# Two adjoining expert stages: where the last ranks, the next row transposes and the last output stand

## What was changed

Four edits. (1) In stage C the ranks of stage B's last tile are issued on TensorE at the end of early tile 1, not after the first layer of early tile 2; in stage B the table is made at the end of VectorE's early tile 1, not within it. (2) In early tile 2 of both stages the transpose of the next rows stands between the two halves of that tile's own second layer, and ScalarE's part of it stands ahead of the squares. (3) SyncE's wait for all scattered rows moves from ahead of the listed tiles into the step of each expert, after the store of the next pad rows. (4) The last tile of stage C puts its second layer into bank 7 of PSUM, and doesn't wait for the output of the tile before it.

```diff
@@ -1131,6 +1131,7 @@
                     if plan:
                         sp.wait_ge(z["fill"], sp.snap(padded, min_val=0, max_val=16 * E))
                         pad(k + 1)
+                    before_me(sp)
 
                 if route:
                     sp.wait_ge(early_ready, 1)
@@ -1141,7 +1142,6 @@
                 early_tiles(sp, cnt, early_tile)
                 sp.wait_ge(table_ready, m + 1)
                 pad(0)
-                before_me(sp)
                 g, _x = tile_loops(sp, cnt, tile, new_expert)
                 if not route:
                     sp.wait_ge(z["kept"], 16 * g)
@@ -1293,10 +1293,10 @@
                     if between:
                         between()
                     h_high(g, 1)
+                    if late_rows:
+                        xs_high(g + 1)
                     if at_end:
                         at_end()
-                    if late_rows:
-                        xs_high(g + 1)
 
                 def last_routing(e):
 
@@ -1338,19 +1338,21 @@
                                 start=(c == 0 and n == 0), stop=(c == KC - 1 and n == 2))
                     i.then_inc(z["mm1"], 1)
 
-                def mm2(t, x, cs):
+                def mm2(t, x, cs, bank=5):
+
                     if cs[0] == 0:
 
                         pe.wait_ge(z["hs_lo"], 2 * t + 1)
                         pe.wait_ge(w_lo[2], split_count(x, 2))
-                        pe.wait_ge(z["y"], t)
+                        if bank == 5:
+                            pe.wait_ge(z["y"], t)
                     else:
                         pe.wait_ge(z["hs_lo"], 2 * t + 2)
                         pe.wait_ge(w_lo[3], split_count(x, 3))
                     for c in cs:
                         for n, (a, w) in enumerate(PARTS):
                             i = nc.tensor.matmul(
-                                ps[:, 5, :], hs[:, a, c, :],
+                                ps[:, bank, :], hs[:, a, c, :],
                                 wts[:, bass.ds(x & 1, 1), w, KC * F + c * D:KC * F + (c + 1) * D
                                     ].rearrange("p o n -> p (o n)"),
                                 start=(c == 0 and n == 0), stop=(c == FC - 1 and n == 2))
@@ -1395,16 +1397,16 @@
                 lag2 = [lagging(pe, 2) for _ in range(2)] if route else None
                 lag3 = lagging(pe, 3) if route else None
 
-                def second_layer(g, x1, part):
+                def second_layer(g, x1, part, bank=5):
                     cs = range(FC // 2) if part == 0 else range(FC // 2, FC)
-                    lag1[part](g, lambda t: mm2(t, x1, cs))
+                    lag1[part](g, lambda t: mm2(t, x1, cs, bank))
 
                 def routing(g):
-                    return ((lambda: lag3(g, ranks)), (lambda: lag2[0](g, x2_T)), (lambda: lag2[1](g, logits))) if route else [None] * 3
+                    return ((lambda: lag3(g, ranks)), (lambda: lag2[0](g, x2_T)), (lambda: lag2[1](g, logits)), None) if route else [None] * 4
 
                 def tile(x, t, g, x1, plan, routes=None, within=None, e=None):
 
-                    first_step, second_step, between = routes or routing(g)
+                    first_step, second_step, between, at_end = routes or routing(g)
                     late_rows = e == EARLY - 1
                     if e is None:
                         behind_g = pe.snap(listed, min_val=0, max_val=LAST_G)
@@ -1432,17 +1434,22 @@
                     if not route:
                         h_T(g)
                     second_layer(behind_g, x1, 1)
+                    if at_end:
+                        at_end()
                     if late_rows:
                         second_layer(None, x, 0)
+                        x_T(g + 1)
                         second_layer(None, x, 1)
-                        x_T(g + 1)
                     if e is None:
                         pe.reg_add(listed, listed, 1)
 
                 def last_routing(e):
 
-                    return ((lambda: lag3(None, ranks)), (lambda: lag2[0](None, x2_T)) if e < 2 else None,
-                            (lambda: lag2[1](None, logits)) if e < 2 else None)
+                    last_ranks = lambda: lag3(None, ranks)
+                    if e == 2:
+                        return [None] * 4
+                    return (last_ranks, (lambda: lag2[0](None, x2_T)), (lambda: lag2[1](None, logits)),
+                            last_ranks if e == 1 else None)
 
                 def early_tile(x, g, x1, e):
                     tile(x, None, g, x1, False, prev[0](e) if prev else None, last_ranks if route and e == 0 else None, e)
@@ -1456,8 +1463,8 @@
                 pe.reg_mov(listed, 0)
                 g, x1 = tile_loops(pe, cnt, tile)
                 if not route:
-                    second_layer(None, x1, 0)
-                    second_layer(None, x1, 1)
+                    second_layer(None, x1, 0, 7)
+                    second_layer(None, x1, 1, 7)
                 return last_routing, lag1
 
             def vector_part(dve, cnt, tail=None, prev=None):
@@ -1480,7 +1487,7 @@
                     dve.tensor_tensor(hs[:, 1, cs, :], ps[:, 3 + half, :].rearrange("p (c t) -> p c t", t=P),
                                       hs[:, 0, cs, :].bitcast(F32), ALU.subtract).then_inc(z["hs_lo"], 1)
 
-                def y_out(t):
+                def y_out(t, bank=5):
                     kept, ob = slot(xring, t, KEPT), slot(outb, t, OUT)
                     dve.wait_ge(z["scattered"], 16 * sent(t))
                     dve.wait_ge(z["kept"], 16 * (t + 1))
@@ -1493,7 +1500,7 @@
                                                  ALU.mult, ALU.add).then_inc(z["y"], 1)
                     else:
                         dve.tensor_copy(idx2[:, bass.ds(t & (OUT - 1), 1)], kept[:, TOK:TOK + 1])
-                        dve.tensor_scalar(ob[:, 0:D], ps[:, 5, :], kept[:, GATE:GATE + 1], None,
+                        dve.tensor_scalar(ob[:, 0:D], ps[:, bank, :], kept[:, GATE:GATE + 1], None,
                                           ALU.mult).then_inc(z["y"], 1)
 
                 def route_norm(t):
@@ -1552,7 +1559,7 @@
                 def routing(g):
                     return ((lambda: lag3(g, route_end)), (lambda: lag2(g, route_norm)), (lambda: lag2b(g, route_pick))) if route else [None] * 3
 
-                def tile(x, t, g, x1, plan, routes=None, output=None, within=None, late_rows=False):
+                def tile(x, t, g, x1, plan, routes=None, output=None, within=None, late_rows=False, at_end=None):
 
                     first_step, second_step, between = routes or routing(g)
                     if not late_rows:
@@ -1589,7 +1598,8 @@
 
                 def early_tile(x, g, x1, e):
                     if route:
-                        tile(x, None, g, x1, False, None, lambda: lag1(e, y_out), make_table if e == 1 else None, e == EARLY - 1)
+                        tile(x, None, g, x1, False, None, lambda: lag1(e, y_out), None, e == EARLY - 1,
+                             make_table if e == 1 else None)
                         if e == 0:
                             place_last()
                     else:
@@ -1607,7 +1617,7 @@
                 if route:
                     total = dve.snap(g + 0, min_val=0, max_val=LAST_T)
                     return last_routing, sent, lag1, last_output, next_table
-                last_output()
+                lag1(None, lambda t: y_out(t, 7))
                 dve.nop()
 
             return z, sync_part, gpsimd_part, scalar_part, tensor_part, vector_part
```

## The program it belongs to

```python
x = attention(q, k, v)                      # 4608 rows of 512
# expert stage B (m = 0)
xc = x[x @ w_skip > 0]; e_idx = argmax(xc @ w_gate); gate = softmax(...)[e_idx]
for e in range(8):
    h = np.maximum(xc[mask] @ w1[e], 0.0)   # 512 -> 1024
    y[mask] = gate * (h @ w2[e])            # 1024 -> 512
x[compute] = xc + y
# expert stage C (m = 1)
logits = norm(x) @ norm(emb).T / tau; e_idx = argmax(logits); gate = softmax(...)[e_idx]
for e in range(8):
    out[mask] = gate * (relu(x[mask] @ w1b[e]) @ w2b[e])
```

## Baseline

| | |
|---|---|
| median of 3 runs | 1120.43 us (1120.02 to 1123.1) |
| the profiled execution, its own time | 1118.11 us |
| its span | 1116.4 us |
| TensorE busy | 1044.0 us, 94% of the span |
| VectorE busy | 608.5 us, 55% |
| ScalarE busy | 425.2 us, 38% |
| mean granted TensorE clock | 0.974 of full speed |
| TensorE in the chain of waits that ended last | 79%; VectorE 8%, issue 5% |

### One profiled run, no edit

One profiled execution on the slowest core, in us unless ns is written; L12 is line 12 of the kernel. 1 busy time (PEld: TensorE's weight loads), 2 busy tenths in 40 slices (PEclk: granted clock), 3 DMA queues, 4 the chain that ended last, 5 costly groups with the idle time before them and its releaser, 6 DMA issues.

```text
span 1116.4 us, 24915 instructions
## 1 busy us (share of the span) xinstructions
PE 1044.0 (94%) x5786; PEld 895.7 (80%) x5787; DVE 608.5 (55%) x1721; ACT 425.2 (38%) x734; POOL 191.8 (17%) x292
## 2 busy tenths in 40 slices
PE   3779889998999999979999988999999999999997
PEld 3779889876888888868888877888888888888885
DVE  6697887674756658576676553632234223425522
ACT  1444445524435445355363314422233223333521
POOL 3233352430100101111101010110002100101111
PEclk9989989899999999989999999999999999999999
DMA  9887790651521614426334113742116211625440
GB/s 232 207 191 198 211 309 33 216 175 58 194 82 58 220 59 143 135 87 233 134 122 139 58 44 121 256 146 75 66 47 217 80 66 47 231 80 202 134 156 25
DMA packets 109941, 153.12 MB, mean 137 GB/s; under 512 B 53127, under 2 KB 69511, under 8 KB 109904
## 3 DMA queue, kind: packets, MB, share of 16 engines
q1 hardware_dynamic: 86304, 72.01, 22.7%
q0 software_dynamic: 22384, 80.62, 20.7%
q10 hardware_dynamic: 1216, 0.04, 0.1%
HBM read 122.59 MB, written 31.10 MB: 138 GB/s over the span
## 4 chain that ended last, share of the span: by engine, by line
PE 79%; DVE 8%; issue 5%; SPq 2%; POOL 2%; DMA 2%; ACT 1%; DVEq 0%; ACTq 0%; POOLq 0%
PE ps L1334 32%; PE ps L1352 32%; PE ps L1364 5%; PE ps L1327 2%; PE ps L1381 2%; PE ps L582 2%; DMA kb<-in_k 1%; SPq L333 1%; PE ps L550 1%; PE ps L605 1%; PE ps L1373 1%; POOL qs L380 1%; POOL rows L416 1%; DVE qmax L745 1%; PE ps L592 1%
## 5 line engine op out<-in xcount | busy, mean ns | idle before, releaser
L1352 PE MATMUL ps<-wts,hs 128*128 (+1 forms) x1608 | 404.0, 400 | 6.0 <-DVE outb L1496 4.6
L1334 PE MATMUL ps<-wts,xs 128*128 (+1 forms) x1608 | 382.6, 394 | 12.6 <-DVE wts L1469 7.0
L1334 PEld LDWEIGHTS ps<-wts,xs 128*128 128x128 f32 x1608 | 305.8, 190 | 78.0 <-issue 13.6
L1352 PEld LDWEIGHTS ps<-wts,hs 128*128 128x128 f32 x1608 | 293.4, 189 | 66.2 <-issue 7.5
L1282 ACT ACTIVATE hr<-ps 128x512 f32<-128x512 f32 x134 | 79.6, 597 | 229.8 <-PE ps L1334 226.6
L1474 DVE TENSOR_TENSOR xs<-ps,xs 128x512 fp32r<-128x512 f32 x68 | 47.0, 692 | 218.8 <-ACT xs L1239 218.8
L1246 ACT CAST hs<-ps 128x512 fp32r<-128x512 f32 x134 | 78.3, 586 | 207.3 <-PE ps L1352 138.4
L1480 DVE TENSOR_TENSOR hs<-ps,hs 128x512 fp32r<-128x512 f32 x134 | 91.9, 687 | 104.2 <-ACT hs L1246 98.1
L1469 DVE TENSOR_TENSOR wts<-stage,wts 128x2048 f32 x48 | 107.5, 2283 | 0.0
L291 POOL DMA_DIRECT2D stage<-in_w x52 | 39.3, 757 | 388.4 <-DVE wts L1469 367.4
L1232 ACT CAST wts<-stage 128x2048 f32 x48 | 89.1, 1908 | 0.3
(11 more groups left out here) (221 smaller groups left out, 1005.4 us busy)
## 6 DMA issues: line engine op xcount, KB each, us to landing
stage<-in_w POOLq DMA_DIRECT2D x52, 1024.0 KB, 7.3
xa<-rows SPq DMA_DIRECT2D x68, 256.0 KB
xring<-rows SPq DMA_DIRECT2D x67, 258.0 KB
vaug<-in_v SPq DMA_DIRECT2D x72, 128.0 KB, 3.2
kb<-in_k SPq DMA_DIRECT2D x8, 1024.0 KB, 6.3
qb<-in_q SPq DMA_DIRECT2D x8, 1024.0 KB, 8.3
stage<-in_w SPq DMA_DIRECT2D x4, 1024.0 KB, 12.8
rows<-padrow SPq DMA_DIRECT2D x15, 258.0 KB, 3.1
```

Of the source, the lines that this page charges most:

```text
L1334: i = nc.tensor.matmul(ps[:, 1 + half, :], xs[:, a, c, :], wts[:, bass.ds(x & 1, 1), w, c * F + half * 512:c * F + half * 512 + 512].rearr ...
L1352: i = nc.tensor.matmul(ps[:, 5, :], hs[:, a, c, :], wts[:, bass.ds(x & 1, 1), w, KC * F + c * D:KC * F + (c + 1) * D].rearrange("p o n -> ...
```

## A guess before measuring

TensorE was taken to bound the kernel. Terms of 4.0 (join), 1.0 (stage B's listed tiles) and 1.5 us (end) sum to 6.5, from 1120.43 to 1113.9 us; predicted 1114.0 us, range 1111.5 to 1117.2.

## On the chip

Run time went down by 0.96%.

| | before | changed |
|---|---|---|
| median | 1121.76 us (1120.02 to 1125.2, 4 runs) | 1110.94 us (1109.46 to 1111.21, 4 runs) |
| ratio, 95% interval | | 0.9904 (0.9882 to 0.9927) |
| measured again beside the later experiments | 1120.54 us (13 runs) | 1110.29 us (4 runs), ratio 0.9909 (0.9885 to 0.9932) |
| span of the profiled executions | 1116.4 and 1119.4 us | 1107.7 and 1108.8 us |
| mean granted TensorE clock | 0.974, 0.974 | 0.981, 0.976 |

The change makes the kernel some 10 us faster, 0.9% of its time.

A forecast was written before the change was run, and what follows sets the result against it.

The forecast's parts named there:

- the three places: Where the change was to act: the join of stages B and C, stage B's listed tiles, and the kernel's end.
- the term for stage B's listed tiles: At stage B's listed tiles, the same transpose move covers 1.88 us; counted as 1.0 us because of bare loads and loop start.
- the join of the two expert stages: At the join of stages B and C: 2.5 us net plus 1.5 us from the clock, 4.0 us in the sum.
- The 2.5: At the join of stages B and C, the net gain claimed before adding the clock's share: 2.5 us.
- The late second layer starts 1.7 us sooner: At the join, earlier ranks let the table finish near 660.5 us, so the late second layer starts some 1.7 us sooner.
- The clock gives 1.5 us: At the join, the granted clock, 0.79 there, falls less with shorter gaps: 1.5 us more.
- The ranks at the end of tile 1 cost 0.2 us: In stage C, issuing the ranks at the end of tile 1 costs about 0.2 us.
- The moved transposes cover 1.89 us at the join: At the join, 12 matmuls cover the 1.89 us wait for rows; the fetch gives back 1 to 1.5 us.
- bare issue: At stage B's listed tiles, TensorE's loads of the table's values and the loop's start stand bare, so only 1.0 us counted.
- The bank removes 1.5 us at the end: At the end, 24 matmuls start at 1104.81 though those ahead ended at 1103.2; their own bank removes 1.5 us.
- The moved SyncE wait is worth nothing: At stage B's listed tiles, it frees a fetch that had already landed in time, so it is worth nothing.

## Review

### Why the prediction was right in its direction and wrong in its size

The prediction said 1114.0 us, 6.4 us less than before, in a range from 1111.5 to 1117.2; measured were 1110.94 us, 10.8 us less than 1121.76, a ratio of 0.9904 (0.9882 to 0.9927). It had the direction and the three places, and lies above the measured time by 3 us; the measured time is below the range. **The step that failed** is the term for stage B's listed tiles, 1.0 us where the traces show 3.3 us; of the difference, 1.8 us come from a part of the change that was given no term. From the first layer of stage B's third early tile to the end, the traces show 8.4 us less. They are made up so: 4.3 us at the join of the two expert stages (forecast 4.0), 3.3 us at stage B's listed tiles (forecast 1.0), 2.0 us at the end (forecast 1.5), and some 1.3 us given back in between.

**The main cause** of the shorter time is the join of the two expert stages, and there TensorE's clock. Before, VectorE waited 3.16 us for the last ranks and made the table late; TensorE stood 3.02 us, the granted clock fell to 0.79 behind that gap, a mean over 7 us in part at 1.2 GHz and in part at 2.4 GHz, and the next two groups of 24 matmuls took 7.23 and 7.33 us against 5.7. With the ranks a tile sooner and nothing else changed, the gap was 1.52 us, the clock stayed at 1.00, the groups took 5.72 and 5.73 us, and the join was 3.6 us shorter, 3.1 of them the clock's; the kernel took 1115.14 us, a ratio of 0.9951 (0.9936 to 0.9966). That part alone is the largest. With the ranks late again and all the rest of the change kept, the join took 3.3 us more, though there none of it was the clock's: a fetch that left late hid the slow matmuls. So the ranks' place is worth 3.3 to 3.6 us in either surrounding, and how much of it is clock depends on what stands behind. The Trainium skill's page "TensorE: Matmul & The Clock Gate" says in its section on loop structure that the loop nest decides whether matmuls stay warm; the traces agree at this join, where three gaps of 3.0 to 3.3 us had slow matmuls behind them and seven of 1.5 us had none.

That the join's total came out right, 4.3 against 4.0 us, is luck: without the clock it gave 1.2 us where 2.5 were forecast, and the clock gave 3.1 where 1.5 were. The 2.5 are also more than their own terms, 1.7 and 1.89 less 1 to 1.5 and 0.2, which make 1.9 to 2.4 us.

Step by step:

- *The late second layer starts 1.7 us sooner once the ranks are a tile sooner.* It does, by 1.5 to 1.8 us.
- *The clock gives 1.5 us.* Mis-sized: it gave 3.1 us, 1.5 in one group and 1.6 in the other. The prediction had read both slow groups and then took about the price of one, since it had the clock fall less behind shorter gaps; here it didn't fall at all.
- *The ranks at the end of tile 1 cost 0.2 us.* Mis-sized: 1.05 us. Besides their own time and a wait for the last pick, 0.54 us of issue stand bare ahead of the next first layer. A likely reason, not tested, is that the sequencer's register work at a tile's start was hidden behind 12 matmuls of 3.00 us before and is not behind two of 0.2 us. It isn't always hidden: 0.37 us of issue stand behind 12 matmuls of 3.03 us at stage C's first listed tile. The Trainium skill's page "Perfetto Trace Analysis" says in its section on TensorE's instructions that the sequencer goes on to the next instruction once one is in the queue; the 0.54 us seen here would fit that, and no run here isolates it.
- *The moved transposes cover 1.89 us at the join and the fetch gives back 1 to 1.5, so 0.4 to 0.9 net.* Right: with them put back alone that stretch took 0.7 us more. TensorE waited 0.52 us for the fetch and 0.37 us for issue.
- *At stage B's listed tiles the change brings 1.0 us.* This is the step that failed: it brought 3.3 us. Of these, 1.5 are the moved transposes, where the forecast feared bare issue that did not show; 1.8 are a part of the change that the forecast had no term for, VectorE making stage B's table after the output of the tile and not ahead of it. With that order put back alone, the stretch from the first layer of tile 2 to its late second layer took 16.85 us again, not 15.08, as in the kernel before (16.83). The rows for it were in the trace of before: TensorE idle 0.50 us for `x` and 1.19 us for ScalarE's relu, which stands in ScalarE's order behind the squares of that same output.
- *The bank removes 1.5 us at the end.* 1.9 to 2.0 us; with bank 5 put back the gap of 1.61 us returned.
- *The moved SyncE wait is worth nothing.* No price is seen: with it put back one stretch was 0.2 us longer, within its scatter, and the fetch behind it left no later.

Three things stay open. The first is the 1.3 us given back. They are slow matmuls in the listed tiles of stage B: near 275 us in one trace of the changed kernel (12 matmuls in 4.04 us), near 500 us in the other (24 in 8.59 us). Of the seven traces with the whole change or all but one part, five had such a patch, and two had none; the three with stage B wholly as before had none. One of the five was the first listed tile with the transposes put back (24 matmuls in 7.32 us behind idle times of 1.64 and 1.88 us), one stood near 279 us, and one near 500 us (8.52 us; the other eight traces have 7.1 to 7.7 there, behind the same wait of 7.05 us for weights). The patch at 275 us stands behind idle times of no more than 1.1 us. So slow matmuls also come behind short gaps, and not in every execution; whether the change brings them was not tried, and a gap of 3 us is shown as the cause at the join alone.

The second is the rest of the time: the times differ by 10 us where the traces account for 8.4 from the third tile on. It fits in the interval and in the attention stage, whose length in ten traces ran over 7 us. The third is the weight of the ranks by times. With the ranks late and the rest of the change kept the kernel took 1115.8 us, a ratio of 0.9967 (0.9952 to 0.9983), some 6 us more than the changed kernel, where the join accounts for 3.3 us and its trace from the third tile on, which has no patch, for 1.5 us. More slow matmuls in the executions that weren't traced could make up the difference; no trace shows them.

### What to carry to other kernels

Before costing a move in a wait-bound place, list for each engine all that stands behind the moved piece, not only what the piece itself waits for: here a table of 6.6 us (233.05 to 239.7 us) ahead of an output held up ScalarE's relu and TensorE through two queues. When a gap ahead of matmuls is shortened and the trace shows slow groups behind it, count all of them, and then ask whether what follows would wait for something later anyway. And two short matmuls put between two long groups cost 1.05 us here, far more than their own time, so look for idle time on both sides of them.

### What the runs showed of the hardware that had not been expected

- At the join the fall of the clock was repeatable to the group: behind gaps of 3.02 and 3.25 us in two traces of the kernel before, 24 matmuls took 7.23 and 7.08 us, and the next 24, behind a further 1.9 us, 7.33 and 7.35. Behind 1.5 us followed by 1.88 us, they took 5.72 and 5.73. Elsewhere a gap of the same length went either way: at stage B's first listed tile 24 matmuls behind 1.88 us took 5.73 and 5.76 us in two kernels and 7.32 us in a third.
- A slow clock need not cost anything. With the ranks put back into the otherwise changed kernel, 12 matmuls took 5.48 us instead of 3.01, at a granted clock of 0.50, which is 1.2 GHz, yet what followed them waited for a fetch that landed later still.
- A releaser inferred by the profile can be wrong by coincidence. The line of the kernel before, from VectorE's timeline, puts a wait down to a fetch,

```profile
251.23 0.17 DVE L1491 COPY outb<-xring  x1 [1.66 <-DMA xring<-rows]
```

  but the program waits there for rows of an earlier tile, whose fetch was issued before 222 us, and the second layer that it needs had ended at 250.93 us (247.90 + 3.03).
